# Experts' products in pairs: two blocks of the first product, then two token tiles of the second

## The diff under test

TensorE takes two blocks in a row and then two token tiles in a row. The code of the other engines is as it was: VectorE still alternates one low part and one accumulation, and ScalarE takes the blocks in order. The number of PSUM banks, all buffers and all operations are the same.

```diff
@@ experts_phase, tensor engine, step(e, g, tb)
                 if tb < 2:
 
                     pe.wait_ge(wlo_ready, (2 * e + g) * PIECES + PIECES // 2 * (tb + 1))
-                for j in range(FC):
+                def up(j):
                     if not (first(e) and g == 0 and tb == 0):
                         pe.wait_ge(lo_ready, (n - 1) * FC + j + 1)
                     for m in range(MC):
...
                     last.then_inc(h_done, 1)
-                    if tb > 0:
-                        down(e, g, (tb - 1) * TC + j, n - 1, j)
-                    elif not (first(e) and g == 0):
-                        down(e if g else e - 1, 1 - g, (NB - 1) * TC + j, n - 1, j)
+
+                for j in range(0, FC, 2):
+                    up(j)
+                    up(j + 1)
+                    for i in (j, j + 1):
+                        if tb > 0:
+                            down(e, g, (tb - 1) * TC + i, n - 1, i)
+                        elif not (first(e) and g == 0):
+                            down(e if g else e - 1, 1 - g, (NB - 1) * TC + i, n - 1, i)
```

## The program it belongs to

```python
# x: 3072 x 384, w_gate: 384 x 8, w1: 8 x 384 x 1024, w2: 8 x 1024 x 384, all float32
P = np.exp(logits - logits.max())          # logits = x @ w_gate
for _ in range(8):                         # normalise rows and columns
    P /= P.sum(1, keepdims=True) + 1e-09
    P /= P.sum(0, keepdims=True) + 1e-09
    P *= N / E
out = np.zeros((N, D))
for e in range(E):
    h = np.maximum(x @ w1[e], 0.0)
    out += P[:, e:e + 1] * (h @ w2[e])
```

## The kernel as it stood

| | before |
|---|---|
| median of 3 runs | 2573.05 us (2569.11 to 2578.26) |
| span of the profiled execution | 2573.7 us |
| TensorE matmuls busy | 2501.1 us, 97% of the span, x16476 |
| VectorE busy | 1185.0 us, 46% |
| ScalarE busy | 873.6 us, 34% |
| GpSimd busy | 429.8 us, 17% |
| first products `ex_h`, three kinds, x1152 each | 456.3, 455.4 and 449.1 us busy, 390 to 396 ns for one |
| second products `ex_y`, three kinds, x1536 each | 517.3, 518.2 and 515.9 us busy, 336 to 337 ns for one |
| granted TensorE clock, 1500 to 2500 us | 1.00 |

### One profiled run, no edit

One profiled execution on the slowest core, in us unless ns is written; L12 is line 12 of the kernel. 1 busy time (PEld: TensorE's weight loads), 2 busy tenths in 40 slices (PEclk: granted clock), 3 DMA queues, 4 the chain that ended last, 5 costly groups with the idle time before them and its releaser, 6 DMA issues.

```text
span 2573.7 us, 42037 instructions
## 1 busy us (share of the span) xinstructions
PE 2501.1 (97%) x16476; PEld 2233.1 (87%) x16476; DVE 1185.0 (46%) x2237; ACT 873.6 (34%) x1898; POOL 429.8 (17%) x350
## 2 busy tenths in 40 slices
PE   6989889989999989999999999999999999999999
PEld 5888888878888869899999998999999998999998
DVE  5766557678777744443333333333333333333332
ACT  5857557756666631111111111111111111111111
POOL 7665547300000011000000000000000000000100
PEclk8989779989999989999999999999999999999999
DMA  1110101020000000000000000000000000000001
GB/s 65 38 44 22 43 23 37 2 86 13 0 0 0 0 25 25 25 1 25 25 1 25 25 1 26 11 15 26 1 25 26 1 25 26 1 25 25 1 13 62
DMA packets 13737, 55.26 MB, mean 21 GB/s; under 512 B 1408, under 2 KB 4608, under 8 KB 11648
## 3 DMA queue, kind: packets, MB, share of 16 engines
q10 hardware_dynamic: 6624, 37.10, 4.1%
q1 hardware_dynamic: 6944, 15.58, 1.9%
HBM read 47.95 MB, written 4.72 MB: 20 GB/s over the span
## 4 chain that ended last, share of the span: by engine, by line
PE 61%; issue 2%; DVE 0%; POOL 0%; DMA 0%; ACT 0%; SPq 0%; POOLq 0%; DVEq 0%
PE ex_y L51 30%; PE ex_h L51 30%; PE ex_logits L51 0%; DMA ex_fold<-fold 0%; POOL ex_w_lo L903 0%; POOL ex_col L917 0%; DVE ex_col L989 0%; DVE ex_r_lo L1038 0%; DVE ex_prob L986 0%; DVE ex_prob L998 0%; DVE ex_row L980 0%; DVE ex_row L984 0%; DVE ex_col L996 0%; DVE ex_acc L1019 0%; ACT ex_r_hi L952 0%
## 5 line engine op out<-in xcount | busy, mean ns | idle before, releaser
L952 ACT ACTIVATE ex_r_hi<-ex_h 128x512 fp32r<-128x512 f32 x384 | 229.0, 597 | 1250.0 <-PE ex_h L51 1250.0
L1038 DVE SCALAR_TENSOR_TENSOR ex_r_lo<-ex_h,ex_r_hi 128x512 fp32r<-128x512 f32 x384 | 265.4, 691 | 760.3 <-ACT ex_r_hi L952 759.7
L51 PE MATMUL ex_y<-ex_w_hi,ex_r_hi 128*128 128x384 f32 x1536 | 517.3, 337 | 0.9 <-DVE ex_r_lo L1038 0.9
L51 PE MATMUL ex_y<-ex_w_hi,ex_r_lo 128*128 128x384 f32 x1536 | 518.2, 337 | 0.0
L51 PE MATMUL ex_y<-ex_w_lo,ex_r_hi 128*128 128x384 f32 x1536 | 515.9, 336 | 0.0
L51 PE MATMUL ex_h<-x_hi,ex_w_lo 128*128 128x512 f32 x1152 | 456.3, 396 | 0.0
L51 PE MATMUL ex_h<-x_lo,ex_w_hi 128*128 128x512 f32 x1152 | 455.4, 395 | 0.0
L51 PE MATMUL ex_h<-x_hi,ex_w_hi 128*128 128x512 f32 x1152 | 449.1, 390 | 0.7 <-issue 0.4
L903 POOL TENSOR_TENSOR ex_w_lo<-ex_stage,ex_w_hi 128x512 fp32r<-128x512 f32 x96 | 123.7, 1290 | 1759.0 <-ACT ex_w_hi L937 1723.6
L1019 DVE SCALAR_TENSOR_TENSOR ex_acc<-ex_y,ex_prob,ex_acc 128x384 f32<-128x384 f32 x340 | 210.0, 618 | 279.8 <-PE ex_y L51 279.7
L51 PEld LDWEIGHTS ex_y<-ex_w_hi,ex_r_hi 128*128 128x128 f32 x1536 | 288.6, 188 | 18.8 <-DVE ex_r_lo L1038 1.4
(11 more groups left out here) (124 smaller groups left out, 3220.5 us busy)
## 6 DMA issues: line engine op xcount, KB each, us to landing
ex_stage<-w_exp ACTq DMA_DIRECT2D x15, 1536.0 KB, 6.3
at_qT<-q_t ACTq DMA_DIRECT2D x10, 512.0 KB, 4.1
out<-ex_acc SPq DMA_DIRECT2D x6, 768.0 KB, 3.5
at_v_in<-v ACTq DMA_DIRECT2D x11, 384.0 KB, 3.0
at_k_in<-k ACTq DMA_DIRECT2D x10, 384.0 KB, 4.8
de_stage<-w_in SPq DMA_DIRECT2D x8, 384.0 KB, 3.3
de_stage<-w_out SPq DMA_DIRECT2D x8, 384.0 KB, 3.2
ex_stage<-w_exp SPq DMA_DIRECT2D x2, 768.0 KB, 5.0
```

Source lines behind the costliest of these rows:

```text
L51: return nc.tensor.matmul(out, lhsT, rhs, start=start, stop=stop)
L952: nc.scalar.activation(r[tb % 2][0][:, j, :], h_bank[j][:], ACT.Relu).then_inc(hi_ready, 1)
L1038: nc.vector.scalar_tensor_tensor(out=r[tb % 2][1][:, j, :], in0=h_bank[j][:], scalar=0.0, in1=r[tb % 2][0][:, j, :].bitcast(F32), op0=ALU.max,
```

## Timing with the edit

Change in run time: -0.35%.

The kernel after takes 2565.18 us (median of 8 runs, 2561.18 to 2572.24) against 2573.66 us before (8 runs, 2569.11 to 2580.24). The ratio is 0.9965 with a 95% interval of 0.9952 to 0.9978, so some 9 us are gained (6 to 12).

The account below looks back on a forecast made before the run. It took TensorE to bound the experts' stage, with nothing feeding it late. No work removed, switches worth nothing and no new wait summed to 0, so 2573 us, no change, range 2566 to 2580.

Parts of the forecast that it names:

- halving the switches is worth nothing, since a switch shows no gap: TensorE in the experts' stage: fewer changes between first and second products save 0 us, as both changes run back to back.
- 8.38 us as before: TensorE's steady part: two blocks and two tiles take 8.38 us in the new order too, a pair being 4.19 us.
- look 0.01 us longer than others: Some spacings of second products, laid to VectorE's PSUM reads; four such in each of 192 pairs would be 7.7 us.
- The rival it named: VectorE's PSUM reads stretch the following tile's second products: 7.7 us more, 2581 us; slower by over 0.3% got 0.08.
- a few microseconds less were as likely: ScalarE's reads leave half of the second products, saving a few microseconds; faster by over 0.3% got 0.09.
- No new wait on data: TensorE's operands in the experts' stage: low part needed after 8.4 us, ready after 3.6, margin 4.8 us; no wait appears.
- The amount of work is the same: Whole kernel: the change removes no matmul, weight load, copy or transfer.

## Review

### Why the prediction was wrong: a change of matmul length costs, without a gap

**Measured.** Two blocks and two tiles in turn, in place of one and one, made the kernel 9 us faster (ratio 0.9965, interval 0.9952 to 0.9978); 2565.18 us against 2573.66 us. The prediction was no change, 2573 us, range 2566 to 2580.

**Main cause.** The first products have 512 moving columns and the second products 384. Whenever TensorE goes from one length to the other, the next 6 to 9 matmuls start slightly further apart, and it ends with the first block or tile: a block takes 2.081 us behind a tile and 2.040 us behind a block; a tile 2.106 us behind a block and 2.080 us behind a tile. One change there and back costs 0.068 us, and the new order has 190 fewer, 12.9 us. One lost wait gave 1.1 us more, and 2.8 us were given back at the returns of a loop, as told below. In the two profiled executions the experts' stage, where alone anything was changed, is 11.3 us shorter. With both kinds at 512 columns and the old order the block took 2.040 us, and the order was worth nothing (2793.84 us one and one, 2792.38 us in pairs). With both at 384 columns in seven of eight experts the tile took 2.08 us in the old order. Four blocks and then four tiles in turn, 285 changes there and back fewer than before, gained 18 us (2557.92 against 2576.52 us).

**The step that failed** was "halving the switches is worth nothing, since a switch shows no gap". The observation was true: the last matmul of a block and the first of a tile stand as close as any two. The conclusion was not, since the cost lies in the spacings behind. The prediction took 2.09 and 2.10 us as what a block and a tile cost, and then counted "8.38 us as before". It compared these with nothing. The kernel before had the reference in its own dense phase: 9 matmuls of 512 columns in 2.04 us, where the experts' 9 took 2.09 us for equal work. 0.04 us in each of 384 blocks is 16 us, which was there to be asked about. It even saw that some spacings of the second products "look 0.01 us longer than others", and gave it to reads by VectorE. These are the slow spacings behind the change of length.

**The rival it named failed too.** It held that VectorE's reads of PSUM might stretch the second products, up to 2581 us. With the ReLU, the low part and the accumulation cut to 8 columns in seven of eight experts, the kernel took 2573.70 us beside 2576.52 us (ratio 0.9993, 0.9981 to 1.0005), the block 2.081 us and the tile 2.106 us, as with full reads. No cost of reads by the other engines shows in the spacings. The prediction said that a few microseconds less were as likely, by ScalarE's reads; that has the right sign and the wrong reason, and its 9% for faster was too low for a term that it had seen and not explained.

**What was right.** No new wait on data came. The prediction worked out that the low part of a block would be ready 4.8 us ahead of its need, and TensorE never waits for it after the change; the one such wait of before, 0.9 us in the first expert, is gone. The amount of work is the same, x16476 matmuls.

**What it did not see.** 2.8 us are given back at the five returns of the loop over the experts, where the last matmul of a tile and the first of the next block start 0.78 to 1.26 us apart, against 0.40 to 0.53 us before. The profile names no releaser ("issue"). The order alone doesn't set this distance. In the old order it was 0.39 to 0.81 us with the reads cut to 8 columns, and 0.86 to 1.34 us with both kinds at 384 columns. With both kinds at 512 it was 0.23 to 0.45 us in either order. The Trainium skill, in the page "Runtime: NRT & Kernel Launch", section "Instruction fetch mechanics", says that a taken branch to a target outside the fetched window has to wait for a fetch. No run here shows that this is the cause; it wasn't tried, and stays open.

The Trainium skill's page "TensorE: Matmul & The Clock Gate", section "Back-to-back issue gap", gives the gap of isolated matmuls at full clock as columns / 2.4 + 2.5 ns. For a stream of weight loads and matmuls, it says, the spacing is set by both, and it puts that at about 131 ns for 512 columns. An estimate by the formula is 216 ns for 512 columns and 162.5 ns for 384. The trace, a stream with a weight load for each matmul at a granted clock of 1.00, agrees with none of these: the steady spacings are 227 and 173 ns, and behind a change of length they average 231 and, over the first six, 178 ns. The measurement decides.

**What stays open.** Why a change of length slows the next 6 to 9 matmuls isn't known from these runs, nor how the cost depends on the two lengths; only 512 with 384 was measured against equal ones.

### What to carry to other kernels

A dense stream of matmuls isn't at its best rate just because it has no gap: compare its mean spacing with that of the same shape elsewhere in the trace, and ask about one or two per cent before calling an order neutral. Where matmuls of 512 and of 384 moving columns alternate in short runs, longer runs of each save some 0.07 us for each change there and back that goes away, as long as no new wait for banks or operands comes of it; for other lengths, measure. Don't widen the shorter ones to get equal lengths: with 512 columns in place of 384 this kernel took 2793.84 us against 2576.52 us. Where the lengths are equal, as in the dense phase here, don't reorder for this.

### What the runs showed of the hardware that was not expected

- Behind a change between 512 and 384 moving columns the spacings are longer: 0.171, 0.175, 0.178, 0.185, 0.176, 0.182 us against a steady 0.173 for 384 columns, and nine of mean 0.231 us against 0.227 for 512. The cost is 0.041 us into 512 and 0.026 to 0.027 us into 384, one and one, in pairs, in fours, and with the reads cut.
- A change of operands, weights and banks at one length costs nothing that these traces resolve: blocks 2.0401 us alternating and 4.0803 / 2 = 2.0402 us in pairs.
- Full reads of PSUM by ScalarE and VectorE beside the matmuls, in place of reads of 8 columns, changed a block or tile by less than 0.001 us in the mean.
- At the five returns of the loop the two matmuls around it were 0.40 to 0.53 us apart in the kernel before and 0.78 to 1.26 us in pairs, but 0.39 to 1.34 us in other kernels with the order of before, and 0.23 to 0.45 us where both kinds had 512 columns. What sets it isn't known.
